# Operands of w_out made while a*b times W3 w_out runs, kept in memory and read back in the half block

## The edit

The operands of w_out are made during the stage of ab times W3 w_out, one for every three tiles from tile 10 on, into `wo_made`, a place that is free then; each (1.75 MiB) is stored to memory (`wo_dram`). In the half block ScalarE's queue loads them over the operands of w_in. Since `wo_made` lies where the operands of y are put, the loads of y and the splits of the first y operands move four to five tiles later and wait for the stores. The first two tiles of g for the output stage are split one and two pairs earlier than before, or at another place of the last pair.

```diff
+        wo_raw = [at(f"wo_raw{i}", 192 + 4 * i, [2, TOK]) for i in range(2)]
+        wo_sum = at("wo_sum", 200, [4, COLS])
+        wo_made = [at(f"wo_made{i}", 98 - 14 * i, [2, OPS, COLS], F32R) for i in range(STEPS)]
+        wo_dram = nc.dram_tensor("wo_dram", (STEPS, P, 2, OPS, COLS), F32, kind="Internal").ap()
...
@@ SyncE
+            def store_wo(i):
+                sp.wait_ge(wo_lo_ready, i + 1)
+                sp.dma_start(wo_dram[i], wo_made[i][:, :, :, :].bitcast(F32)).then_inc(wo_stored[i // WO_FIRST], 16)
...
             for m in range(3, TILES):
                 load_ab(m)
-                if m == 4 * FA:
+                if m in (6, 7):
+                    load_wo(m - 6)
+                if m >= 16 and m % 3 == 1 and (m - 16) // 3 < STEPS:
+                    store_wo((m - 16) // 3)
+                    if (m - 16) // 3 + 2 < STEPS:
+                        load_wo((m - 16) // 3 + 2)
+                if m == 5 * FA - 3:
                     for q in (0, 1, 3):
                         load_y(0, q)
-                if m == 5 * FA:
+                if m == 5 * FA + 2:
                     load_y(0, 2)
...
@@ GpSimd
+            for i in range(STEPS):
+                wo_sums(i)
             early_sums(0)
             late_sums(0)
...
-            wo_sums(0)
-            wo_sums(1)
-            g_sums(0)
-            for i in range(2, 6):
-                wo_sums(i)
-            g_sums(1)
-            wo_sums(6)
-            wo_sums(7)
-            for m in range(2, STEPS * GROUPS):
+            for m in range(STEPS * GROUPS):
                 g_sums(m)
...
@@ TensorE, output
-                    pe.wait_ge(wo_lo_ready, i + 1)
+                    pe.wait_ge(wo2_loaded[i], 16)
...
@@ ScalarE (VectorE's wo_lo and g_lo move in the same way)
             for m in range(4, TILES):
                 ab_hi(m)
...
+                if m >= 10 and m % 3 == 1 and (m - 10) // 3 < STEPS:
+                    wo_hi((m - 10) // 3)
-                if g == 4 and f == 4:
+                if g == 5 and f == 0:
                     operand_hi(0, B11)
                     operand_hi(0, T1)
-                if g == 4 and f == 6:
+                if g == 5 and f == 2:
                     operand_hi(0, B22)
                     operand_hi(0, T2)
-                if g == 5 and f == 4:
+                if g == 6 and f == 0:
                     operand_hi(0, T3)
                     operand_hi(0, B21)
                     operand_hi(0, T4)
...
+            def load_wo2(i):
+                act.wait_ge(wo_stored[0], 16 * WO_FIRST)
+                act.wait_ge(wo_stored[1], 16 * (STEPS - WO_FIRST))
                 act.wait_ge(prod_done[6], A_STEPS + STEPS * LAST + i + 1)
+                act.dma_start(wo2[i][:, :, :, :].bitcast(F32), wo_dram[i]).then_inc(wo2_loaded[i], 16)
...
                     if n == LAST and pair:
-                        wo_hi(pair - 2)
+                        load_wo2(pair - 2)
+                        load_wo2(pair - 1)
+                    if n == LAST and pair == 4:
+                        g_hi(0)
...
-                    if n == LAST and pair:
-                        wo_hi(pair - 1)
+                    if n == LAST and pair == 6:
+                        g_hi(1)
...
-            g_hi(1)
-            wo_hi(6)
-            wo_hi(7)
+            load_wo2(STEPS - 2)
+            load_wo2(STEPS - 1)
             for m in range(2, STEPS * GROUPS):
                 g_hi(m)
```

More of the change, by code:

```diff
@@ L70, in attention_bilinear_prelu @@
     AB_RAW, AB_HL = 5, 5
-    WO_BEHIND = {0: 0, 1: 1, 3: 6, 4: 7, 7: 2, 8: 3, 11: 4, 12: 5}
-    G_BEHIND = {2: 0, 5: 1}
+    G_BEHIND = {1: 0, 3: 1, 5: 2, 7: 3}
     def slot(r):
@@ L171, in attention_bilinear_prelu @@
         gt = [at(f"gt{i}", 184 + 8 * i, [4, TOK]) for i in range(2)]
-        wo_raw_at = [46, 54, 46, 54, 46, 54, 62, 78]
-        wo_raw = [at(f"wo_raw{i}", wo_raw_at[i], [2, TOK]) for i in range(STEPS)]
+        wo_raw = [at(f"wo_raw{i}", 192 + 4 * i, [2, TOK]) for i in range(2)]
+        wo_sum = at("wo_sum", 200, [4, COLS])
+        wo_made = [at(f"wo_made{i}", 98 - 14 * i, [2, OPS, COLS], F32R) for i in range(STEPS)]
         wo2 = [at(f"wo2_{i}", wop_at[i], [2, OPS, COLS], F32R) for i in range(STEPS)]
-        g_raw = [at(f"g_raw{i}", (70, 94, 74, 82)[i], [2, TOK]) for i in range(G_SLOTS)]
-        g_sum = [at(f"g_sum{i}", (86, 90, 78)[i], [4, COLS]) for i in range(3)]
+        g_raw = [at(f"g_raw{i}", (70, 94, 78, 86)[i], [2, TOK]) for i in range(G_SLOTS)]
+        g_sum = [at(f"g_sum{i}", (74, 82, 90)[i], [4, COLS]) for i in range(3)]
         g_hl = [at(f"g_hl{i}", (100, 42, 56)[i], [2, OPS, COLS], F32R) for i in range(O_SLOTS)]
@@ L185, in g_sum_of @@
         def g_sum_of(m):
-            return g_sum[0 if m == 0 else (m - 1) % 3]
+            return gt[m][:, :, HALF:] if m < 2 else g_sum[(m - 2) % 3][:, :, :]
         w3o_dram = nc.dram_tensor("w3o_dram", (FA, P, TOK), F32, kind="Internal").ap()
@@ L282, in attention_bilinear_prelu @@
         alpha_negated = sem("alpha_negated")
-        wo_loaded = [sem(f"wo_loaded{i}") for i in range(4)]
+        wo_loaded = [sem(f"wo_loaded{i}") for i in range(2)]
+        wo_stored = [sem(f"wo_stored{i}") for i in range(2)]
+        wo2_loaded = [sem(f"wo2_loaded{i}") for i in range(STEPS)]
         wo_summed = sem("wo_summed")
@@ L352, in result @@
             return 2 * 4 * (4 * n + pair // 2) + RESULTS.index((i - pair, q))
[L354 to L360, removed]
+        WO_FIRST = 5
         def wo_parts(i):
-            dst, rw = wo2[i], wo_raw[i]
+            dst, rw = wo_made[i], wo_raw[i % 2]
             return [(dst[:, :, 0, :], rw[:, 0, 0:COLS]), (dst[:, :, 1:3, :].rearrange("p e o c -> p e (o c)"), rw[:, 1, :]),
-                    (dst[:, :, 3:, :], wo_sum(i))]
+                    (dst[:, :, 3:, :], wo_sum[:, :, :])]
         def g_parts(m):
@@ L369, in g_parts @@
             return [(dst[:, :, A11, :], rw[:, 0, 0:COLS]), (dst[:, :, A12:S1, :].rearrange("p e o c -> p e (o c)"), rw[:, 1, :]),
-                    (dst[:, :, S1:, :], g_sum_of(m)[:, :, :])]
+                    (dst[:, :, S1:, :], g_sum_of(m))]
         def out_bank(g, j):
@@ L464, in load_y @@
                     sp.wait_ge(w3o_lo_ready, FA)
+                    sp.wait_ge(wo_stored[0], 16 * WO_FIRST)
                     if q == 2:
@@ L510, in load_wo @@
             def load_wo(i):
-                place, times = wo_slot(i)
-                if times == 1:
-                    sp.wait_ge(prod_done[{0: 0, 1: 1, 6: 2, 7: 4}[i]], A_STEPS + STEPS * LAST)
+                if i < 2:
+                    for k in range(3):
+                        sp.wait_ge(ab1_stored[k], 16 * len(range(k, A_STEPS, 3)))
+                    for k in range(2):
+                        sp.wait_ge(ab2_stored[k], 16 * len(range(k, A_STEPS, 2)))
                 else:
@@ L516, in load_wo @@
                 for h in range(2):
-                    sp.dma_start(wo_raw[i][:, h, :], w_in_out[i + STEPS * h][:, TOK:W]).then_inc(wo_loaded[place], 16)
+                    sp.dma_start(wo_raw[i % 2][:, h, :], w_in_out[i + STEPS * h][:, TOK:W]).then_inc(wo_loaded[i % 2], 16)
+            def store_wo(i):
+                sp.wait_ge(wo_lo_ready, i + 1)
+                sp.dma_start(wo_dram[i], wo_made[i][:, :, :, :].bitcast(F32)).then_inc(wo_stored[i // WO_FIRST], 16)
             def load_g(m):
@@ L522, in load_g @@
                 n, t = divmod(g, 2)
[L523 to L526, removed]
+                if m < 4:
+                    sp.wait_ge(prod_done[(3, 6, 4, 5)[m]], A_STEPS + STEPS * LAST)
                 else:
@@ L621, in _ @@
                             k = 4 * (pair // 2) + (0, 3, 1, 2).index(q)
-                            if k in WO_BEHIND:
-                                load_wo(WO_BEHIND[k])
                             if k in G_BEHIND:
@@ L632, in store_out @@
                     sp.dma_start(rows, o_sb[g % 2][a][:, :, :]).then_inc(out_stored[g % 2], 16)
-            for m in range(2, STEPS * GROUPS):
+            for m in range(4, STEPS * GROUPS):
                 load_g(m)
@@ L757, in wo_sums @@
             def wo_sums(i):
-                place, times = wo_slot(i)
-                rw, dst = wo_raw[i], wo_sum(i)
+                rw = wo_raw[i % 2]
                 b11, b12, b21, b22 = rw[:, 0, 0:COLS], rw[:, 0, COLS:], rw[:, 1, 0:COLS], rw[:, 1, COLS:]
[L761 to L767, removed]
+                pool.wait_ge(wo_loaded[i % 2], 32 * (i // 2 + 1))
+                if i:
+                    pool.wait_ge(wo_lo_ready, i)
+                nc.gpsimd.tensor_tensor(wo_sum[:, 0, :], b12, b11, ALU.subtract).then_inc(wo_summed, 1)
+                nc.gpsimd.tensor_tensor(wo_sum[:, 2, :], b22, b12, ALU.subtract).then_inc(wo_summed, 1)
                 pool.wait_ge(wo_summed, 4 * i + 2)
-                nc.gpsimd.tensor_tensor(dst[:, 1, :], b22, dst[:, 0, :], ALU.subtract).then_inc(wo_summed, 1)
```

(51 more changed lines are left out.)

## The program it belongs to

```python
def reference(q, k, v, moe_w1, moe_w2, moe_w3, moe_w_out, moe2_w_in, moe2_w_out, moe2_alpha):
    x = chunked_attention(q, k, v)                  # 4608 tokens x 512, chunks of 64 keys
    a, b = x @ moe_w1, x @ moe_w2                   # 512 x 1024 each
    y = ((a * b) @ moe_w3) @ moe_w_out              # 1024 x 1024, 1024 x 512
    h = y @ moe2_w_in                               # 512 x 2048
    g = maximum(h, 0) + moe2_alpha * minimum(h, 0)
    return g @ moe2_w_out                           # 2048 x 512
```

## Where the time went without the edit

| what | before |
|---|---|
| time, median of 3 runs | 1481.57 us (1479.19 to 1486.05) |
| the profiled execution | 1479.08 us, span 1477.3 us |
| TensorE busy | 1385.0 us (94%) |
| VectorE busy | 958.8 us (65%) |
| ScalarE busy | 626.3 us (42%) |
| GpSimd busy | 511.9 us (35%) |
| bytes moved by DMA | 232.85 MB, mean 158 GB/s |

### One profiled run, no edit

The page is one execution under the profiler, slowest core; times in us unless marked ns, Lnnn a source line. Parts: engine busy times, 40 slices in busy tenths (PEclk is TensorE's granted clock), DMA queues, the critical chain, the costliest instruction groups (busy, mean ns, idle before and its releaser), DMA issues.

```text
span 1477.3 us, 25015 instructions
## 1 busy us (share of the span) xinstructions
PE 1385.0 (94%) x9888; PEld 1210.4 (82%) x9888; DVE 958.8 (65%) x1300; ACT 626.3 (42%) x1132; POOL 511.9 (35%) x512
## 2 busy tenths in 40 slices
PE   7889999999999999999999999999447999999998
PEld 5667778788789888888867888888447999999998
DVE  6776866757645523542678787867557777677674
ACT  5654332423311234443656565656343433433432
POOL 2234322322312000342740202013159766666652
PEclk9999999999999999999999999999678999999999
DMA  7565746465436645552344434444332343343331
GB/s 271 186 243 180 251 163 212 153 222 196 146 127 226 219 150 192 174 181 95 114 145 140 158 142 158 142 143 161 97 114 86 132 140 130 130 140 131 130 136 50
DMA packets 96581, 232.85 MB, mean 158 GB/s; under 512 B 9680, under 2 KB 15824, under 8 KB 92752
## 3 DMA queue, kind: packets, MB, share of 16 engines
q1 hardware_dynamic: 92864, 192.46, 38.6%
q10 hardware_dynamic: 3600, 38.80, 7.6%
HBM read 146.28 MB, written 84.93 MB: 157 GB/s over the span
## 4 chain that ended last, share of the span: by engine, by line
PE 76%; DVE 7%; DMA 3%; POOL 2%; issue 2%; ACT 2%; SPq 0%; DVEq 0%; ACTq 0%; POOLq 0%
PE bank L817 25%; PE bank L821 24%; PE bank L818 24%; DVE pos L1723 2%; DVE xop L1456 1%; DMA g_dram<-pos 1%; PE bank L860 1%; PE bank L846 1%; PE bank L835 1%; DVE wo L1456 1%; DVE gt L1680 1%; ACT pos L1357 1%; DMA wo_raw<-w_in_out 1%; ACT gt L1358 0%; DMA yb<-y_dram 0%
## 5 line engine op out<-in xcount | busy, mean ns | idle before, releaser
L817 PE MATMUL bank<-wo,g_hl 128*128 128x256 f32 x1008 | 287.8, 285 | 27.0 <-issue 17.6
L818 PE MATMUL bank<-wo,g_hl 128*128 128x256 f32 x1008 | 287.2, 285 | 0.0
L821 PE MATMUL bank<-wo,g_hl 128*128 128x256 f32 x1008 | 287.1, 285 | 0.0
L817 PEld LDWEIGHTS bank<-wo,g_hl 128*128 128x128 f32 x1008 | 195.7, 194 | 27.7 <-issue 27.5
L818 PEld LDWEIGHTS bank<-wo,g_hl 128*128 128x128 f32 x1008 | 195.7, 194 | 0.0
L821 PEld LDWEIGHTS bank<-wo,g_hl 128*128 128x128 f32 x1008 | 195.6, 194 | 0.0
L1456 DVE TENSOR_TENSOR g_hl<-g_raw,g_hl 128x256 fp32r<-128x256 f32 (+1 forms) x144 | 123.7, 898 | 103.8 <-ACT g_hl L1385 103.8
L817 PE MATMUL bank<-yop,wop 128*128 128x512 f32 x448 | 175.5, 392 | 5.1 <-ACT gt L1340 2.9
L821 PE MATMUL bank<-yop,wop 128*128 128x512 f32 x448 | 174.4, 389 | 0.0
L818 PE MATMUL bank<-yop,wop 128*128 128x512 f32 x448 | 174.4, 389 | 0.0
L1680 DVE TENSOR_TENSOR gt<-bank,gt 128x512 f32<-128x512 f32 (+1 forms) x200 | 122.9, 633 | 76.9 <-PE bank L821 72.5
(11 more groups left out here) (158 smaller groups left out, 3073.0 us busy)
## 6 DMA issues: line engine op xcount, KB each, us to landing
g_dram<-pos SPq DMA_DIRECT2D x128, 256.0 KB, 2.5
g_raw<-g_dram SPq DMA_DIRECT2D x64, 512.0 KB, 4.2
wab_ring<-wab_dram ACTq DMA_DIRECT2D x16, 1792.0 KB, 8.3
qk<-qkv SPq DMA_DIRECT2D x36, 512.0 KB, 5.3
ab_raw<-ab_dram SPq DMA_DIRECT2D x72, 256.0 KB, 2.9
yb<-y_dram SPq DMA_DIRECT2D x21, 512.0 KB, 5.4
vh<-qkv SPq DMA_DIRECT2D x36, 256.0 KB, 4.0
y_dram<-y_out ACTq DMA_DIRECT2D x9, 1024.0 KB, 4.0
```

The lines of the kernel that those rows point to most:

```text
L817: nc.tensor.matmul(dst, stat(HI), mov(HI), start=first, stop=False, skip_group_check=onto)
L818: nc.tensor.matmul(dst, stat(LO), mov(HI), start=False, stop=False, skip_group_check=onto)
L821: return nc.tensor.matmul(dst, stat(HI), mov(LO), start=False, stop=last, skip_group_check=onto)
```

## Forecast, written ahead of the run

TensorE was taken to bound the kernel nearly everywhere except from the half block to the first output group. 35 us saved there less 6 us for the stores gave 29 us saved: 1453 us, range 1438 to 1470.

## Timing with the edit

The kernel now needs 1.4% less time.

| | before | after |
|---|---|---|
| time, median of 4 runs | 1483.59 us | 1462.28 us (1458.96 to 1464.16) |
| ratio | | 0.9857 [0.9823, 0.9891] |
| profiled execution, span | 1477.3 us | 1458.7 us |
| bytes moved by DMA | 232.85 MB | 262.22 MB |

The kernel became 21 us faster. The forecast was 1453, range 1438 to 1470.

The account below looks back on a forecast made before the run.

Parts of the forecast that it names:

- the stretch from the half block to the first output group holds the gain: 1008 to 1148 us: TensorE, elsewhere the bound, is busy for only 90.8 of 140 us, partly at a lowered clock.
- taking w_out out there saves 35 us net: Half block to end near 1066 instead of 1078 us, first output group near 1113 instead of 1148: about 35 us saved.
- the reloads of w_out "just" fit: Eight loads, 66 us of queue time, first near 1022 us, last wanted near 1100; small stores of g slowed a little.
- 63 us of waits and slow clock: Between 1008 and 1148 us, 666 matmuls would need 77 of 140 us at full clock; about 63 us are waits and slow clock.
- chain of PSUM sums, activations and stores: Half block to first output group: each pair of steps still runs through this chain, so the rest beyond 35 us saved stays.
- VectorE's 22 us of work and 13 us of waiting are the price: Half block to first output group: VectorE loses 11.3 + 11.1 us of work and 13.2 us of waiting for ScalarE.
- the stores cost the earlier stage 6 us: Stage of ab times W3 w_out: eight stores, 66 us, ahead of ab's loads; ten buffered tiles hide most, 6 us charged.
- VectorE and ScalarE have room there: Stage of ab times W3 w_out: claimed that both engines have room there; no size given.
- The early splits of g: Behind the half block: two tiles of g readied before the products end, so the 15 us hole should nearly close.

## Looking back

### Why the prediction was right, and which terms were mis-sized

The main cause of the gain: the eight operands of w_out were made in the half block by a relay of load, GpSimd sums, ScalarE and VectorE, and this relay cost the kernel 46 us. Each engine of the relay waits for the one before it. With the relay left out of the kernel before, and nothing put in its place, the time fell from 1481.0 to 1435.0 us (ratio 0.9681 [0.9663, 0.9699]). The change takes the relay off that path, but pays for it in traffic. The ledger, from the ratios to the kernel before, taken of 1481 us:

| part | how it was isolated | worth |
|---|---|---|
| relay out of the half block | kernel before without it, ratio 0.9681 | -47 us |
| the rest, most likely the two tiles of g split early | kernel after without the bytes of its stores and reloads, ratio 0.9635; not isolated | -7 us |
| stores of 14.7 MB in the stage of ab times W3 w_out | stores put back, 0.9691 | +8 us |
| reloads of 14.7 MB in and behind the half block | reloads put back, 0.9857 | +25 us |
| sum | | -21 us |

By the intervals of the ratios a row is good to 3 or 4 us, the reloads' to 6.

Point by point:

1. **That the stretch from the half block to the first output group holds the gain: right.** Half block, hole and output became 27.7 us shorter, while the four full blocks before them stayed within 0.7 us.

2. **That taking w_out out there saves 35 us net: right in kind, too large by about 7.** The prediction let the half block end 58 us after its start and TensorE needed 60.2; it let the hole close, and it closed (17.9 to 0.2 us). What it left too optimistic is what follows: TensorE starts the output at once and then waits before the fifth tile of g, so that the output stage is only 1.8 us shorter.

3. **That the reloads of w_out "just" fit, with the stores of g "slowed a little": this is the term that was wrong.** The prediction counted queue time (eight reloads of 8.3 us, 66 us, before the last is wanted), found room and put nothing for it into its sum. The reloads did arrive in time; TensorE was not held by one of them. But they held others. Of four stores of g issued between 1037.7 and 1042.4 us, with two reloads in flight, the median took 10.2 us to land; of four issued between 1050.3 and 1052.5, just before the next two reloads, 1.8 us. ScalarE waited 30.1 us for such stores, and 10.1 us when the reloads carried no data; the half block took 60.2 and 44.1 us, the output 375.5 and 366.0. With the reloads' data put back alone the time rose by 25 us. How much of this the late stores cost and how much the late load of the fifth tile of g (12.0 us, and TensorE stood 5.6 us before that tile) was not told apart by a run.

4. **What the half block could have gained was mis-sized the other way.** The prediction counted 63 us of waits and slow clock between 1008 and 1148 us, expected to save 35 and left 28 in place, because each pair "still runs through its chain of PSUM sums, activations and stores". That chain alone is no limit: with the relay left out TensorE was busy for 40.85 of 42.5 us of the half block, at full clock. Without the bytes of stores and reloads the change saves 54 us, where the prediction had 35. So 19 us too little of gain stood against 25 us of reloads that were left out, and the two errors nearly cancelled: that the forecast of 29 us saved came near the measured 21 is in good part luck.

5. **That VectorE's 22 us of work and 13 us of waiting are the price: partly.** The prediction named as the gain what VectorE works and waits for w_out. With the loads and sums left out of the kernel before and the splits on ScalarE and VectorE kept, 28 us of the 46 went, and 18 were left with the splits. The larger part of the price was the waiting at the front of the relay, which the prediction did not price: GpSimd waited 50.1 us for the loads and ScalarE 27.7 us for the sums.

6. **That the stores cost the earlier stage 6 us: right.** The stage of ab times W3 w_out went from 197.3 to 204.1 us, and back to 197.3 when the stores carried no data, with all the added work in place; the whole kernel gained 8 us by that. That VectorE and ScalarE have room there is thereby shown as well.

7. **The early splits of g.** The prediction let them close the hole. With g split late the time was the same (1461.79 against 1462.28 us): the hole was 5.7 us and the output 8 us shorter. What they are worth when no reload delays the next tiles was not isolated; the ledger leaves 7 us for them and whatever else differs.

### What to carry to other kernels

Before a bulk transfer is moved into a stretch, look there for small transfers with few buffers behind them: here it was not whether the bulk arrived in time that decided, but what late stores with four buffers cost the engine that refills them. No run tried more buffers, smaller reloads or another place for them. A move that empties a critical stretch is priced best by leaving the work out altogether and looking at what remains; here that gave 46 us of possible gain, and the traffic of the change cost 33.

### What the runs showed of the hardware

Small stores on one queue were slowed by bulk loads on another. In the kernel after, 16 stores of g of 128 KB that were issued while reloads of 1.79 MB from ScalarE's queue were in flight took 5.5 to 11.9 us to land; 12 that were issued with none in flight took 1.7 to 2.6 us, and the other four, issued behind a load of g of 512 KB within 2.2 us before the first reloads, 4.8 to 8.4. With the reloads' data left out the 32 stores took 1.8 to 5.3 us, median 2.7. These are the DMA issues of the kernel after in the two stretches, 1038 to 1048 us and 1048 to 1053 us:

```profile
g_half<-pos SPq DMA_DIRECT2D x4, 128.0 KB, 10.2
...
g_half<-pos SPq DMA_DIRECT2D x4, 128.0 KB, 1.8
```

The Trainium skill, "DMA: Bandwidth & Descriptors", section "Issuing engines are not separate DMA queues", says that transfers issued from several engines share the same 16 DMA engines and interleave; the trace agrees: between 1038 and 1048 us ScalarE's queue moved 2.68 MB and SyncE's 1.14 MB. In that stretch a store of 128 KB lasted nearly as long as the bulk beside it (11.0 us, with reloads that landed 9.9 and 15.0 us after their issue).

The waits cost TensorE twice. In the half block with the reloads the granted clock averaged 0.89 and its 336 matmuls kept it busy for 46.4 us; without their data the clock stayed at 1.00, the higher of its two levels (2.4 GHz), and the same matmuls took 40.9 us. So of the 16 us that the half block lost to the reloads, some 10.6 are time in which TensorE stood and 5.5 are slower matmuls. The clock fell with the waits: TensorE was busy for all of 1030 to 1040 us at 1.00, stood for nearly half of the next 10 us, and the average went to 0.83 and then 0.66:

```profile
1030.00:1040.00 10.00, 10.00 (x86) 10.00 (x85) 6.89 (x15) 4.84 (x15) 2.98 (x4) 1.00 0.89 298
1040.00:1050.00 10.00, 5.22 (x32) 4.72 (x30) 1.55 (x4) 1.87 (x6) 1.39 (x2) 0.83 0.90 348
1050.00:1060.00 10.00, 7.46 (x43) 7.46 (x43) 6.28 (x15) 6.58 (x18) 1.59 (x3) 0.66 0.80 283
```

A load of 1.79 MB in 8.3 us, the rate of the kernel before that the prediction counted with, is some 220 GB/s. With reloads, loads and stores of g in flight together, the 10 us from 1090 us of the kernel after moved 397 GB/s:

```profile
1090.00:1100.00 10.00, 9.33 (x65) 9.36 (x66) 2.60 (x4) 0.10 (x1) 0.34 (x1) 0.83 1.00 397
```
